# Attention loads of batches 2 and 3: whole tensors from SyncE's queue, or quarters from GpSimd's

**Trace summary.** One profiled execution on the slowest core, in us unless ns is written; L12 is line 12 of the kernel. 1 busy time (PEld: TensorE's weight loads), 2 busy tenths in 40 slices (PEclk: granted clock), 3 DMA queues, 4 the chain that ended last, 5 costly groups with the idle time before them and its releaser, 6 DMA issues. The chain is left out here.

```text
span 730.9 us, 14537 instructions
## 1 busy us (share of the span) xinstructions
PE 693.8 (95%) x5112; PEld 623.1 (85%) x5113; DVE 446.5 (61%) x955; ACT 316.2 (43%) x579; POOL 339.2 (46%) x357
## 2 busy tenths in 40 slices
PE   5979888899999998899999999999999999999997
PEld 4758657799999997789899998998999889999996
DVE  6746657554543574865556788555556976656651
ACT  4858752242330442543434364434343654343333
POOL 5534110533222341164646796545458864646431
PEclk9989998999999999999999999999999999999999
DMA  8973767684753943310101024201011122101002
GB/s 342 338 241 101 263 245 295 219 320 163 273 206 145 350 139 120 119 59 30 58 29 59 30 80 159 79 30 58 29 59 45 43 101 73 57 30 59 30 0 87
DMA packets 41561, 94.35 MB, mean 129 GB/s; under 512 B 5732, under 2 KB 14948, under 8 KB 40352
## 3 DMA queue, kind: packets, MB, share of 16 engines
q1 hardware_dynamic: 38272, 84.97, 33.1%
q0 software_dynamic: 3232, 8.63, 3.4%
HBM read 83.90 MB, written 12.32 MB: 132 GB/s over the span
## 5 line engine op out<-in xcount | busy, mean ns | idle before, releaser
L1465 PE MATMUL prod<-xs_hi,ab_hi 128*128 128x384 f32 x490 | 167.7, 342 | 3.6 <-DVE sig L1275 1.9
L1466 PE MATMUL prod<-xs_hi,ab_lo 128*128 128x384 f32 x490 | 165.6, 338 | 0.0
L1470 PE MATMUL prod<-xs_lo,ab_hi 128*128 128x384 f32 x490 | 126.0, 338 | 0.0
L738 POOL TENSOR_TENSOR w<-u,p_sb 128x384 f32<-128x384 f32 x35 | 35.4, 1010 | 160.3 <-issue 152.4
L1465 PEld LDWEIGHTS prod<-xs_hi,ab_hi 128*128 128x128 f32 x490 | 92.2, 188 | 20.5 <-ACT xs L854 5.1
L1466 PEld LDWEIGHTS prod<-xs_hi,ab_lo 128*128 128x128 f32 x490 | 91.9, 188 | 8.8
L1470 PEld LDWEIGHTS prod<-xs_lo,ab_hi 128*128 128x128 f32 x490 | 89.1, 188 | 0.0
L1494 PE MATMUL out_ps<-o_hi,h_lo 128*128 128x512 f32 x216 | 85.7, 397 | 0.0
L1493 PE MATMUL out_ps<-o_lo,h_hi 128*128 128x512 f32 x216 | 85.6, 396 | 0.0
L1492 PE MATMUL out_ps<-o_hi,h_hi 128*128 128x512 f32 x216 | 85.3, 395 | 0.0
L1434 PEld LDWEIGHTS H_ps<-xgT,w_sb 128*128 128x128 f32 x704 | 80.2, 192 | 2.5 <-DVE xgT L1118 1.7
(11 more groups left out here) (203 smaller groups left out, 1360.9 us busy)
## 6 DMA issues: line engine op xcount, KB each, us to landing
w_sb<-w_dram SPq DMA_DIRECT2D x32, 512.0 KB, 5.0
w_raw<-w_dram SPq DMA_DIRECT2D x32, 512.0 KB, 6.8
ab<-gv_dram SPq DMA_DIRECT2D x36, 384.0 KB, 2.9
ab<-gv_dram SPq DMA_DIRECT2D x36, 128.0 KB, 3.0
xb<-x_rows SPq DMA_DIRECT2D x18, 256.0 KB, 4.4
out_dram<-o_sb SPq DMA_DIRECT2D x18, 256.0 KB, 2.0
k_sb<-kT_dram SPq DMA_DIRECT2D x3, 1280.0 KB, 9.3
v_raw<-v_dram SPq DMA_DIRECT2D x3, 1280.0 KB, 10.2
```

Source lines behind the costliest of these rows:

```text
L738: g_.tensor_tensor(w5[:], u2[:], p5_sb[:], ALU.add).then_inc(w5_ready, 1)
L1465: mm(dst[:, 0:HB], ab_hi[at][:, w, c], xs_hi[:, x - 1, c], start=(c == 0), stop=False)
L1466: mm(dst[:, 0:HB], ab_lo[at][:, w, c], xs_hi[:, x - 1, c], start=False, stop=False)
L1470: last = mm(dst[:, 0:HB], ab_hi[at][:, w, c], xs_lo[:, x - 1, c], start=False, stop=(c == 1))
```

**Starting point.**

- median of 3 runs: 727.7 us
- profiled execution: 730.9 us, span 730.9 us
- TensorE busy over the span: 693.8 us (95%)
- attention, up to the last value products: about 88 us
- value products of steps 14, 15, 16 and 17 start at: 46.67, 48.37, 50.24 and 51.92 us
- DMA share, 34 to 36, 40 to 42, 50 to 52 and 52 to 54 us: 0.93, 0.82, 0.91, 1.13
- GpSimd waiting for `v_raw` in the first 150 us: 18.8 us in 5 waits

**Computes.**

```python
scores = scale * np.matmul(q, k.transpose(0, 1, 3, 2))
mask_plain = (rel >= 0) & (rel < 32)                          # heads 0 to 3
mask_dil = (rel >= 0) & (rel < 32 * 4) & (rel % 4 == 0)       # heads 4 to 7
scores = np.where(masks, scores, -1e9)
attn = np.exp(scores - scores.max(-1, keepdims=True))
attn = attn / (attn.sum(-1, keepdims=True) + 1e-09)
x = np.matmul(attn, v)
# then, on x as 2304 rows of 512: _moe_ref (8 experts), _moe2_ref (gate, value and output products)
```

**Modification.** The table of loads goes from SyncE's loop. In GpSimd's loop each turn from s = 3 on waits until the value products of step s - 3 are done, and issues one quarter (by columns) of a load of batch 2 or 3 from GpSimd's queue, in the order q, k, v; 24 quarters in turns 3 to 26. The wait for the step nine before is gone, as the wait for three before implies it; the new wait holds for the copies of batch 0 too. The waits for batches 2 and 3 count four quarters per tensor.

```diff
-LOADS = {1: (2, "q"), 3: (2, "k"), 5: (2, "v"), 10: (3, "q"), 12: (3, "k"), 14: (3, "v")}
+QUARTERS = 4
+AHEAD = 3
...
-                if s in LOADS:
-                    of, what = LOADS[s]
-                    if what == "q":
-                        load_q(of)
-                    elif what == "k":
-                        load_k(of)
-                    else:
-                        load_v(of)
...
+            def load_quarter(b, what, n):
+
+                whole, rows, landed = {"q": (q_sb[b][:], qT, qk_in), "k": (k_sb[b][:], kT, qk_in),
+                                       "v": (v_raw[b][:].rearrange("p n c -> p (n c)"), v, v_in)}[what]
+                wide = whole.shape[1] // QUARTERS
+                pool.dma_start(whole[:, n * wide:(n + 1) * wide], rows[b, :, n * wide:(n + 1) * wide]).then_inc(landed[b], 16)
+
+            quarters = [(b, what, n) for b in range(2, BATCH) for what in "qkv" for n in range(QUARTERS)]
+
             for s, (b, t) in enumerate(ORDER):
+                if s >= AHEAD:
+                    pool.wait_ge(o_done, CREDIT + s + 1 - AHEAD)
+                    if s - AHEAD < len(quarters):
+                        load_quarter(*quarters[s - AHEAD])
                 if b == 0:
                     pool.wait_ge(first_v_in if t < FIRST_TILES else rest_v_in, 16)
                 else:
-                    pool.wait_ge(v_in[b], 16)
-                if b >= 1:
-                    pool.wait_ge(o_done, CREDIT + s + 1 - GROUPS)
+                    pool.wait_ge(v_in[b], 16 if b == 1 else 16 * QUARTERS)
...
                 if b >= 1 and t == 0:
-                    pe.wait_ge(qk_in[b], 32)
+                    pe.wait_ge(qk_in[b], 32 if b == 1 else 32 * QUARTERS)
```

**Effect.** Slower: a run takes 1.1% more time than it did.

The change makes the kernel slower: 734.69 us median of 12 runs (730.2 to 738.32) against 726.77 us for the kernel before in the same comparison, ratio 1.0108, interval 1.0072 to 1.0144. That is 7.9 us more, 5 to 10 by the interval. The prediction was 723.6 us. All ratios compare only executions within 1.5% of the fastest of their kernel, which in one comparison (the last quarter sooner, the same with the copies nine ahead, the halves) leaves out 8 of 29 executions of the kernel before, whose median over all 29 was 727.8 us, so that there ratios and medians differ by up to 0.5%.

What follows compares the result with a forecast made beforehand. The prediction took attention, the first 88 us, to be bound by TensorE, with everything behind it hanging on its end. It summed 727.7 - 7.3 + 3.2 = 723.6 us, between 717 and 733.

Steps and rivals of the forecast that it cites:

- holes that go: In attention, TensorE's idle 3.00 and 1.98 us and the low clock after them cost 9.8 us; three quarters return: -7.3 us.
- GpSimd's turns: In attention, GpSimd's 2.1 us a step against TensorE's 1.75 over 24 steps, half counted, less 1 of slack: +3.2 us.
- the -7.3 us: Gain in attention from spreading the large loads: three quarters of 9.8 us lost to two TensorE holes and the low clock.
- 1 us of slack: In attention, GpSimd's lead before TensorE waits for values, taken off the 4.2 us of turn cost, leaving +3.2 us.
- The prediction's slower way: In attention, holes stay and GpSimd's full 8.4 us less 2 of slack counts: 734 us; slower by over 0.5%, chance 0.23.

Runs made afterwards that it cites:

- the last quarter sooner: The change with a second quarter issued in each of turns 10, 12 and 14, the last going out in turn 23: 733.53 us, ratio 1.0074.
- the same with the copies nine ahead: Quarters from GpSimd with second quarters in turns 10, 12 and 14, but copies nine steps ahead instead of three: 728.94 us, ratio 0.9997.
- the halves: The change with each tensor loaded in two halves, one every second turn, copies still three ahead: 728.01 us, ratio 1.0056.
- the two other kernels with whole loads: The kernel before with copies three ahead: 734.2 us, ratio 1.0070; that kernel with four reads of x_all issued inside GpSimd's loop: 727.53 us, ratio 0.9988.

**Why the prediction was wrong.**

The prediction was 727.7 us, less 7.3 for holes that go, plus 3.2 for GpSimd's turns; the kernel went the other way, from 726.77 to 734.69 us.

**The main cause of the slower time** is that the change puts GpSimd on the path that sets the end: its turns with an issue are longer than TensorE's steps, the last quarter lands late, and the reads that routing needs go out late. With loads in halves every second turn and the copies again nine steps ahead, still from GpSimd's queue, the kernel took 725.81 us, ratio 0.9976 (0.9943 to 1.0009) where the change has 1.0108: the whole loss is gone.

**The step that failed most** is the -7.3 us: one profiled execution's holes were priced as a standing cost. The kernel with halves and copies nine ahead has neither long holes nor GpSimd's costs, and it gained 1.7 us on the kernel before (from a gain of 4.1 to a loss of 0.7, by the interval): that is what the end of the holes is worth on balance. The second failed step is what was put at nothing: the last quarter's landing (1.3 to 3.3 us) and the late reads (2.5 us).

Where the value products of the steps start, in profiled executions (us):

| | before, holes in steps 11 and 17 | before, a hole in step 11 only | the change | halves, copies nine ahead |
|---|---|---|---|---|
| span | 730.9 | 723.3 | 732.5 | 723.8 |
| step 14 | 46.67 | 41.29 | 40.80 | 41.15 |
| step 26 | 71.56 | 62.48 | 65.54 | 63.07 |
| step 29 | 77.01 | 67.94 | 74.25 | 68.53 |
| last pair of steps | 85.77 | 75.57 | 81.89 | 76.16 |
| routing | 88.58 | 78.40 | 87.26 | 78.97 |

Against the second column the change is 0.5 us ahead at step 14. It then loses 3.55 us up to step 26 (24.74 against 21.19), 3.25 up to step 29 (8.71 against 5.46), nothing to the last pair, and 2.54 from there to routing (5.37 against 2.83). That is 8.9 us at routing; with 0.3 behind it, it is the whole 9.2 us between the two spans. An estimate of the change's sum from these numbers is -1.7 for the holes, +4.6 for the turns, +1.3 to +3.3 for the last quarter and +2.5 for the reads, 6.7 to 8.7 us in all; 7.9 were measured.

1. *GpSimd's turns pace TensorE: the term was right, its size came near by two errors.* The prediction counted 2.1 us a turn against 1.75 us a step, halved the excess over 24 steps because a quarter has fewer rows than the transfers whose issue took 0.85 us, took off 1 us of slack, and had +3.2 us. The issue takes 0.54 us, but 0.60 us of idle time stands before it where the next copy would have started after 0.23, so a turn grows by 0.9 us: the full estimate, not half. The slack was 2.4 us, not 1 (the copies of step 3 end at 17.65 us, its products start at 20.01), and it lasted up to step 11. Measured: 3.6 us from step 14 to 26, and 1.1 before that (steps 11 to 14 took 6.31 us, and 5.25 with the loads in halves), so 4.6 us; a second profile of the change has 3.5 and 0.5. With the loads in halves, every second turn, steps 14 to 26 took 22.69 us rather than 24.74.

2. *The last quarter's landing was left out.* It is issued one turn before the turn that waits for all four. Issued at 64.20 us, it let the copy start at 68.51; GpSimd idled 3.12 us, TensorE 1.77, and part of two steps ran at a granted clock of 0.50. That cost 3.25 us in one profile and 1.3 in the other (6.80 against 5.46). With the last quarter three turns sooner the gap was gone, though the kernel's time did not move beyond noise (ratio 1.0074, 1.0038 to 1.0109). A transfer of 320 KB took 4.3 us in the median from issue to landing. The Trainium skill (DMA: Bandwidth & Descriptors, Anatomy of one DMA) fits 2.0 us plus the bytes at 436 GB/s, by which I estimate 2.8 us; beside the stores the trace gives half as much again.

3. *The late reads of `x_all` were left out.* The prediction looked at the copies only as something TensorE waits for. But GpSimd issues the reads that routing needs behind its last copy, and three ahead means that this copy waits for step 32, not 26. The reads started at 81.83 us, together with the last value products, where in the kernel before they start well ahead of them; TensorE waited 3.93 us for them and began routing at the lower clock (eight transposes 1.91 us, against 1.09). With only the copies moved to three ahead and the loads untouched, the kernel took 734.2 us, ratio 1.0070; with four of its five reads issued from inside the copy loop it took 727.5, ratio 0.9988. That pair shows that the late reads cost, and is the clearest of the single steps: 6 us apart, 2 to 10 by the two intervals, of which the timeline shows 3.2. Whether they cost more than the turns is not shown; in the first profile of the change they are the smaller (2.5 against 4.6 us). On the full change the same move won less (1.0108 to 1.0071, inside the intervals), and late steps of attention got gaps of 1.24 and 1.39 us, as its copies had no slack left for the issues.

4. *The holes: right that they would go, wrong in what they were worth.* The prediction read one profiled execution, with two holes and the low clock after both, 9.8 us in all, and expected three quarters of it back. Another execution of the same kernel had one hole of 2.17 us and no loss of clock: routing started 10.2 us sooner and the span was 7.6 us shorter (723.3 against 730.9). Within one comparison the kernel before spreads over 720 to 734 us; the holes and the clock behind them account for most of the early difference between its profiles. Against the one-hole execution the change won only 0.5 us up to step 14: the hole of 2.17 us is gone, but its first products start 0.76 us later (14.13 against 13.37) and GpSimd's turns have by then cost 1.1. That is also why the change runs level with the slow executions of before (a third profile, with both holes, took 734.6 us) and 9 us behind its fast ones.

The prediction took the holes for instructions that come late while large loads fill the DMA engines. The first half of that the traces show. The holes stood in step 11 in all three profiles of before (3.00, 2.17 and 2.17 us) and in step 17 in two of them (1.98 us both), and in one of the two places in each of the two other kernels with whole loads (1.08 and 2.25 us). Each of these seven ended 1.25 to 1.46 us after a packet of 16 KB had landed on the DMA queue that the profile calls "instruction"; I take it for TensorE's, since three small holes (0.16 and 0.17 us in step 14, 0.33 us in step 17) end 1.30 to 1.39 us after such a packet too, and where these three steps show no hole the packet landed 1.36 to 3.75 us before. The Trainium skill (Runtime: NRT & Kernel Launch, Instruction fetch mechanics) says that instructions are fetched in blocks through a DMA queue of the engine's own and that crossing a block is mostly hidden; the packets and the places, three steps apart, agree with blocks, and 2 to 3 us is not hidden. That the large loads are what makes the packet start late is argued from the comparison: in the kernels with quarters or halves none over 0.62 us stood within a group of matmuls, and none over 0.33 us within value products.

The prediction's slower way reached 734 us by holes that stay and GpSimd's full excess less 2 us of slack, 6.4 us. That the time was met is luck: the holes went, the turns cost 4.6 us, and the last quarter's landing and the late reads took the rest. Quarters on a second queue showed no cost of their own: with the copies nine ahead they ran at 1.0015 (up to 1.0046 by the interval), with the last quarter sooner as well at 0.9997, and halves at 0.9976.

**What to carry to other kernels.**

Before slowing an engine down to pace something, read what stands behind that work in its program: a transfer issued after the last copy starts late with it (here 2.5 us on the path). Count an issue on a computing engine with the idle time in front of it (here 0.54 + 0.60 us), and compare the turn with the step it must keep up with. Profile a kernel whose times spread by 2% more than once before pricing an idle gap, and take the loads' last piece out early enough for its landing time of some 4 us.

**What the runs showed of the hardware that was not expected.**

- A hole within a run of matmuls that wait for no semaphore, at the same few instructions in every execution, 0 to 3.0 us long with whole loads of 1.2 MB in flight and at most 0.62 us with pieces of 0.3 or 0.6 MB. Each of the ten within value products ended 1.25 to 1.46 us after a packet of 16 KB landed on the instruction queue. After 2.17 us the granted clock stayed at 1.00 in one execution and fell to 0.50 in another.
- An issue of 0.3 MB costs GpSimd 0.54 us, but idle time of 0.60 us stands before it where copy follows copy after 0.23 us.
- SyncE's queue is no free place for pieces either: with 24 quarters behind the stores it issued two of them (62.07 and 64.11 us) after TensorE had run out of keys, and TensorE stood idle 9.22 us.
